# Clustered attention on one core: the softmax shift as one rounded row, its transposes at other slots

## The edit

Each row maximum is kept as one value: the reduction writes it negated straight into column 0 of `maxcol`, which is now plain fp32, and the value is rounded when ScalarE copies the transposed row into `q1`. The cast, the subtraction and the tile `negmax` are gone, and so is the second extra row of `q1` and `k1`. On TensorE the transposes of head 1 stand at the start of slot 4 and those of the next pair's head 0 at the start of slot 10; ScalarE's copies keep their slots.

```diff
--- before.py
+++ after.py
@@ -62,7 +62,7 @@
 HI1 = (0, D)
 MASK1 = (D, 0)
 MAX1 = (D + G, G)
-ROWS1 = (D + G + 2, P)
+ROWS1 = (D + G + 1, P)
 ROWSA = (D + C, P)
 
 QHI2, QLO2 = (0, D), (D, 0)
@@ -127,8 +127,7 @@
     cwin = sb(attn, "cwin", [P, KC * 4, C])
     cfirst = sb(attn, "cfirst", [P, KC * 4])
     halfmax = sb(attn, "halfmax", [P, 2 * KC, 2])
-    negmax = sb(attn, "negmax", [P, 2, KC])
-    maxcol = sb(attn, "maxcol", [P, 2, KC // 2, 2, G], F32R)
+    maxcol = sb(attn, "maxcol", [P, 2, KC // 2, 2, G])
     attn.close()
 
 
@@ -391,9 +390,9 @@
             pool.memset(f32(q1[i][1][G:2 * G, :]), 0.0).then_inc(rows_set, 1)
             pool.memset(f32(k1[i][1][G:2 * G, :]), 0.0).then_inc(rows_set, 1)
             pool.wait_ge(rows_set, 4 * i + 2)
-            pool.memset(f32(k1[i][1][G:G + 2, :]), 1.0).then_inc(rows_set, 1)
+            pool.memset(f32(k1[i][1][G:G + 1, :]), 1.0).then_inc(rows_set, 1)
             pool.drain()
-            pool.memset(f32(k1[i][0][MAX1[0]:MAX1[0] + 2, :]), 1.0).then_inc(rows_set, 1)
+            pool.memset(f32(k1[i][0][MAX1[0]:MAX1[0] + 1, :]), 1.0).then_inc(rows_set, 1)
         pool.drain()
         pool.wait_ge(rows_set, 8)
 
@@ -420,7 +419,7 @@
 
         def query_masks(q, i):
 
-            pool.memset(f32(q1[i][1][MAX1[1]:MAX1[1] + 2, :]), 0.0).then_inc(parts_pool, 1)
+            pool.memset(f32(q1[i][1][MAX1[1]:MAX1[1] + 1, :]), 0.0).then_inc(parts_pool, 1)
             pool.drain()
             pool.wait_ge(onehot_t_ready, q + 1)
             pool.sem_inc(parts_begun, 1)
@@ -548,8 +547,8 @@
         def max_rows(q, i, h):
             act.wait_ge(maxrow_ready, 2 * q + h + 1)
             for half in range(2):
-                act.activation(q1[i][h][MAX1[h]:MAX1[h] + 2, half * HALF:(half + 1) * HALF],
-                               side[half * G:half * G + 2, 0:HALF], ACT.Copy).then_inc(maxrow_kept, 1)
+                act.activation(q1[i][h][MAX1[h]:MAX1[h] + 1, half * HALF:(half + 1) * HALF],
+                               side[half * G:half * G + 1, 0:HALF], ACT.Copy).then_inc(maxrow_kept, 1)
 
         def exps(p, n, cut):
 
@@ -769,11 +768,11 @@
                       k1[i][h][r, half * HALF:(half + 1) * HALF], start=True, stop=True).then_inc(rough_ready, 1)
 
         def max_rows(q, h):
-            pe.wait_ge(max_step, 6 * q + 3 * h + 3)
+            pe.wait_ge(max_step, 2 * q + h + 1)
             pe.sem_inc(maxrow_begun, 1)
             for t in range(KC // 2):
                 mm = pe.transpose(side[0:2 * G, t * P:(t + 1) * P],
-                                  f32(maxcol[:, h, t, :, :]).rearrange("p a b -> p (a b)"), ident[:, :])
+                                  maxcol[:, h, t, :, :].rearrange("p a b -> p (a b)"), ident[:, :])
             mm.then_inc(maxrow_ready, 1)
 
         def scores(p, i, n, half):
@@ -824,7 +823,6 @@
 
 
             q = p + 1
-            first_pair = isinstance(p, int) and p == 0
             similarities = [(x, t) for x in range(2) for t in range(KC)] if front else []
             for n in range(SLOTS):
                 units = units_of(p, n, back)
@@ -841,6 +839,14 @@
                             sims(q + 1, i, place + 1, *similarities.pop(0))
 
                 even = n % 2 == 0
+                if n == 4:
+                    if front:
+                        pe.wait_ge(onehot_step, 5 * (q + 1) + 2)
+                    max_rows(p, 1)
+                if n == 10 and back:
+                    if front:
+                        pe.wait_ge(q_zeroed, 2 * (q + 1) + 2)
+                    max_rows(q, 0)
                 unit()
                 sim()
                 for half in range(2):
@@ -867,18 +873,6 @@
                                 unit()
                             if n == 7 and front and (chunk, half) == (n, 1):
                                 spread(q + 1, 0)
-
-                            if n == 3 and (chunk, half) == ((n - 1, 1) if first_pair else (n, 0)):
-                                if front:
-                                    pe.wait_ge(onehot_step, 5 * (q + 1) + 2)
-                                max_rows(p, 1)
-                            if chunk == n and half == 0:
-                                if n == 9:
-                                    if front:
-                                        pe.wait_ge(q_zeroed, 2 * (q + 1) + 2)
-                                    max_rows(q, 0)
-                if n == 3 and not cut:
-                    max_rows(p, 1)
 
         pe.sem_inc(scores_ready, GIVEN)
 
@@ -1069,7 +1063,7 @@
         dve.memset(onehot[:, :, :], 0.0)
         dve.memset(onesb[:, :], 1.0)
         dve.memset(has_w[:, :], 0.0)
-        dve.memset(f32(maxcol[:, :, :, :, :]), 0.0)
+        dve.memset(maxcol[:, :, :, :, :], 0.0)
         dve.memset(xt[:, :, 0:1], 0.0).then_inc(setup_dve, 1)
         dve.wait_ge(setup_dve, 1)
         dve.wait_ge(setup_pool, 3)
@@ -1160,14 +1154,9 @@
         def maximum(q, h):
 
             dve.wait_ge(halfmax_ready, UNITS * q + 2 * KC * (h + 1))
-            dve.tensor_reduce(negmax[:, h, :], halfmax[:, KC * h:KC * (h + 1), :], AX.X, ALU.max,
+            tiles = halfmax[:, KC * h:KC * (h + 1), :].rearrange("p (a t) c -> p a t c", a=2)
+            dve.tensor_reduce(maxcol[:, h, :, :, 0].rearrange("p t a -> p a t"), tiles, AX.X, ALU.max,
                               negate=True).then_inc(max_step, 1)
-            tiles = negmax[:, h, :].rearrange("p (a t) -> p t a", a=2)
-            dve.wait_ge(max_step, 6 * q + 3 * h + 1)
-            dve.tensor_copy(maxcol[:, h, :, :, 0], tiles).then_inc(max_step, 1)
-            dve.wait_ge(max_step, 6 * q + 3 * h + 2)
-            dve.tensor_tensor(maxcol[:, h, :, :, 1], tiles, f32(maxcol[:, h, :, :, 0]),
-                              ALU.subtract).then_inc(max_step, 1)
 
         def divide(p, i, n):
```

## The program it belongs to

```python
q_assign = np.argmax(np.einsum('bhsd,hcd->bhsc', q_n, c_n), axis=-1)
k_assign = np.argmax(np.einsum('bhsd,hcd->bhsc', k_n, c_n), axis=-1)
mask = q_assign[:, :, :, None] == k_assign[:, :, None, :]
scores = scale * np.matmul(q, k.transpose(0, 1, 3, 2))
scores = np.where(mask, scores, -1000000000.0)
scores = scores - np.max(scores, axis=-1, keepdims=True)
attn = np.exp(scores)
attn = attn / (np.sum(attn, axis=-1, keepdims=True) + 1e-09)
out = np.matmul(attn, v)
```

## Baseline

| what | value |
|---|---|
| time, median of 3 | 723.72 us (722.31 to 723.76) |
| span of the profiled execution | 719.9 us |
| TensorE matmul busy | 687.6 us, 96% |
| VectorE busy | 405.4 us, 56% |
| ScalarE busy | 303.6 us, 42% |
| GpSimd busy | 261.1 us, 36% |
| 137 to 172 us: TensorE, VectorE, ScalarE, GpSimd busy | 33.61, 30.86, 26.12, 26.28 of 35 us |

### Its profile

How to read it: one execution, slowest core, us unless ns; L and a number is a source line. 1 busy time by engine, 2 the same in 40 slices (tenths; PEclk the granted TensorE clock), 3 DMA queues, 4 the chain that set the end, 5 groups by cost and what they waited for, 6 DMA issues and landing times.

```text
span 719.9 us, 10911 instructions
## 1 busy us (share of the span) xinstructions
PE 687.6 (96%) x3739; PEld 629.2 (87%) x3739; DVE 405.4 (56%) x706; ACT 303.6 (42%) x641; POOL 261.1 (36%) x217
## 2 busy tenths in 40 slices
PE   7799999999999998987999999999999999999998
PEld 6587878778787785787999999998999999999998
DVE  4767798898989799696254553556522131130210
ACT  1366767777768865726152443302121120120210
POOL 6767777777878788350000000139100000000000
PEclk9999999999999999998999999999999999999999
DMA  7011010202020003030000000054000000000000
GB/s 222 1 45 45 23 48 20 67 0 67 0 66 0 22 1 140 26 128 0 1 0 0 0 0 1 11 208 132 1 1 23 22 0 22 22 0 33 11 11 33
DMA packets 23231, 26.16 MB, mean 36 GB/s; under 512 B 13984, under 2 KB 16800, under 8 KB 23200
## 3 DMA queue, kind: packets, MB, share of 16 engines
q1 hardware_dynamic: 23200, 25.76, 11.2%
HBM read 22.61 MB, written 3.15 MB: 36 GB/s over the span
## 4 chain that ended last, share of the span: by engine, by line
PE 78%; DVE 15%; issue 4%; ACT 2%; DMA 1%; POOLq 0%; DVEq 0%; SPq 0%; ACTq 0%
PE ps_s L932 8%; PE ps_s L934 8%; PE ps_v L934 8%; PE ps_s L933 8%; PE ps_v L932 8%; PE ps_v L933 8%; PE ps_v L819 7%; PE ps_x L768 4%; PE ps_s L794 3%; DVE halfmax L1157 3%; PE ps_s L795 3%; DVE sums L1177 2%; PE ps_s L731 2%; PE ps_x L932 2%; PE ps_x L934 2%
## 5 line engine op out<-in xcount | busy, mean ns | idle before, releaser
L1157 DVE TENSOR_REDUCE halfmax<-ps_x 128x1 f32<-128x384 f32 x186 | 99.9, 550 | 27.2 <-PE ps_x L768 26.0
L768 PE MATMUL ps_x<-k,q 128*128 128x384 f32 (+1 forms) x186 | 89.5, 486 | 2.5 <-DVE halfmax L1157 1.4
L464 POOL TENSOR_TENSOR plo<-whole,phi 128x768 fp32r<-128x768 f32 x42 | 79.8, 1900 | 26.4 <-ACT phi L562 22.0
L707 ACT ACTIVATE h2h<-ps_s 128x384 fp32r<-128x384 f32 x48 | 23.6, 492 | 155.3 <-PE ps_s L934 155.3
L819 PE MATMUL ps_v<-probs,vones 128*128 128x384 f32 x216 | 88.2, 498 | 0.6 <-ACT sums L575 0.4
L794 PE MATMUL ps_s<-q,k 128*128 128x384 f32 x192 | 71.7, 374 | 1.6 <-ACT q L551 0.5
L1343 DVE SCALAR_TENSOR_TENSOR h2l<-ps_s,h2h 128x384 fp32r<-128x384 f32 x48 | 26.7, 557 | 74.6 <-ACT h2h L707 74.6
L795 PE MATMUL ps_s<-q,k 98*128 98x384 f32 (+1 forms) x192 | 65.9, 343 | 0.0
L934 PE MATMUL ps_v<-h2h,c2l 128*128 128x384 f32 x192 | 64.1, 334 | 0.0
L932 PE MATMUL ps_s<-uh,c1h 128*128 128x384 f32 x192 | 64.1, 334 | 0.0
L933 PE MATMUL ps_s<-ul,c1h 128*128 128x384 f32 x192 | 64.1, 334 | 0.0
(11 more groups left out here) (175 smaller groups left out, 1781.8 us busy)
## 6 DMA issues: line engine op xcount, KB each, us to landing
stage<-in_w_ch SPq DMA_DIRECT2D x8, 768.0 KB, 4.5
qraw<-in_q_t SPq DMA_DIRECT2D x8, 384.0 KB, 3.3
kraw<-in_k_t SPq DMA_DIRECT2D x8, 384.0 KB, 4.0
vones<-in_v SPq DMA_DIRECT2D x16, 192.0 KB, 2.8
out_t<-result SPq DMA_DIRECT2D x16, 192.0 KB, 1.9
stage<-in_w_k SPq DMA_DIRECT2D x4, 512.0 KB, 3.8
stage<-in_w_v SPq DMA_DIRECT2D x4, 512.0 KB, 3.2
stage<-in_w_tok SPq DMA_DIRECT2D x2, 768.0 KB, 4.5
```

The lines of the kernel that those rows point to most:

```text
L464: pool.tensor_tensor(plo[k % 2][:, :], whole[k % 2][:, :], f32(phi[k % 2][:, :]), ALU.subtract).then_inc(plo_done, 1)
L768: pe.matmul(rough_bank(q, n), q1[i][h][r, t * P:(t + 1) * P], k1[i][h][r, half * HALF:(half + 1) * HALF], start=True, stop=True).then_inc( ...
L1157: dve.tensor_reduce(halfmax[:, n // 2, n % 2:n % 2 + 1], rough_bank(q, n), AX.X, ALU.max).then_inc(halfmax_ready, 1)
```

## Forecast, written ahead of the run

Attention was taken as bound by a chain of waits alternating between TensorE and VectorE. Gains 4.2 + 2.1 + 1.4 + 0.5 less 2.5 us of new waits gave 5.7 us; forecast 718.3 us, range 714.0 to 722.4.

## Timing with the edit

The kernel needs nearly the same time, 0.4% less.

The changed kernel takes 720.21 us (median of 20 runs, 716.44 to 723.15) where the kernel before takes 723.52 us (20 runs, 720.97 to 726.21). The ratio is 0.996 with a 95% interval of 0.9947 to 0.9974: faster by 0.4%.

The account below looks back on a forecast made before the run.

Parts of the forecast that it names:

- the waits removed: TensorE's stops before the transposes in attention: 4.2 us on the zeroing, 2.1 and 1.4 us, and 0.5 us at the start.
- the new waits: TensorE waiting for ScalarE's two copies after the later transposes: 0.2 us on each of 14 places, 2.5 us in all.
- the vanished wait for the query zeroing: TensorE's wait before the transposes while VectorE zeroes queries; without the subtraction and with later transposes, 4.2 us should vanish.
- way to the other side: Copies end about 0.6 us late at all 14 places, exponentials late too: 8 us lost against 8 gained, or 726 us; slower 0.06.
- 2.1 us of waits for the subtraction: Part of TensorE's 5.5 us waiting on VectorE's subtraction, besides 3.38 us at the last maximum; counted as gain.
- 1.4 us at the last maximum: TensorE reaches the last maximum's transposes early, so only the cast and the subtraction are saved there, about 1.4 us.
- 0.5 us "at the start": Saving at the start of attention, put at about 0.5 us.
- VectorE's relief: Some 0.5 to 2 us per maximum; may give a little more on the chain, or be swallowed by other subtractions meeting GpSimd's.

## Afterwards

### Why the prediction was right in direction and range, and where its sum was wrong

The forecast was 718.3 us, within 714.0 to 722.4, faster; measured were 720.21 us against 723.52, a ratio of 0.996 (0.9947 to 0.9974). The range held the time, but the gain was 3.3 us where the sum said 5.7 and the forecast time meant 5.4, and the reason given for it was half wrong. That the range held is partly luck: the waits removed were put too high and the new waits too low, and what made up for a part of it had no number in the sum.

**The main cause of the outcome.** The change is faster because a six-column subtraction is gone that VectorE ran behind head 0's maximum while GpSimd subtracted beside it: it took 1.62 to 1.74 us in the four steady pairs where it takes 0.17 us alone. This half of the change is worth more than the whole. With the one reduction, and the transposes at their old places, a pair takes 32.21 us instead of 33.53, and the kernel 717.83 us against 722.39. A cast and a subtraction put back behind head 0's maximum bring back 33.4 to 33.5 us in just the three pairs in which one of them was held, and leave 32.17 us in the pair in which neither was. Two reductions put back in their place were not held, and three of four pairs stayed at 32.1 to 32.3 us. Both kernels keep the single extra row, so the row taken away is not the cause.

The Trainium skill, page "SBUF — State Buffer", section "Who interferes with whom", says that a VectorE instruction with two SBUF inputs contends with a GpSimd instruction that reads SBUF, that the port pair the two share is an exclusive lock, and that the order of issue decides which of them is blocked. The trace agrees: GpSimd's subtraction started at 163.89 us and took 1.82 us, VectorE's started at 163.99 us and ended at 165.73 us, while the reductions, which have one input, took 0.15 to 0.17 us at all 16 maxima, though 13 of them started while a GpSimd instruction ran.

**The later slots are a loss, not a part of the gain.** The prediction credited the vanished wait for the query zeroing, a VectorE instruction behind the subtraction, to both parts of the change. Moved alone, with the cast and the subtraction kept, the transposes no longer wait for the zeroing either, but the kernel takes 724.84 us against 722.39, ratio 1.0037: TensorE stands at the rough matmuls instead, 4.4 us where it was 1.1. In these pairs a wait that is stepped over comes back at the next instruction that needs VectorE. With the one reduction in place the later slots cost 0.56 us a pair (32.77 against 32.21), of which about 0.46 belong to slot 10.

**The term for the new waits was too small.** The prediction put 0.2 us on each of 14 places, which is 2.8 us, and took 2.5 us for all. The traces show 4.2 us in 15 places for ScalarE's copies, against 0.5 before, and 1.9 us for exponentials, against 0.4: 5.2 us more. The size for the copies was near (0.28 us a place, against 0.2). What was missed is that the exponentials stand behind the copies on ScalarE, which has idled 1.74 us for the transposes, and come late as well; the prediction named this only in its way to the other side.

**One wait was counted twice.** The prediction added up 4.2 us of waits for the zeroing, 2.1 us of waits for the subtraction, 1.4 us at the last maximum and 0.5 us at the start. The 5.5 us of waits for the subtraction in the trace before are two places, 3.38 us at the last maximum and 2.12 us at the first. The sum took the 2.1 us as removable and added 0.5 us "at the start", which is the same place. There 2.12 us became 1.72, so 0.4 us; at the last maximum 3.38 became 1.60, so 1.8 us against the 1.4 forecast. The waits removed are 4.2 + 1.8 + 0.4 = 6.4 us, not 8.2, and with 5.2 us of new ones the waits that show come to 1.2 us. The two traces differ by 2.7 us. In the four steady pairs 3.0 us were won, and of them 4.2 us of waits gone less 2.5 us of new ones, so 1.7 us, show as idle time of TensorE. The listing of waits leaves the other 1.3 us out: TensorE's whole idle time between the marks fell from 4.90 us to 2.65, so by 0.5 us more than the listed waits, and its busy time from 129.20 us to 128.43, by 0.8 us, with 706 matmul records in both. The prediction said that a part of TensorE's work is stretched by waits and that VectorE's relief may give more, but gave it no number.

**The strongest way to the other side came in kind, not in size.** It had the copies end 0.6 us late at each of 14 places, with the exponentials late behind them, and the time at 726 us. Both waits came, but the longest for the copies was 0.8 us and their mean 0.28.

### What to carry to other kernels

A tiny instruction is not priced by its median: look at its maximum, and at what the neighbour engine does at that moment. Here a subtraction of six columns took up to 1.74 us, as long as the GpSimd instruction beside it had still to run, and four such meetings cost 5.3 us of the kernel's time (4 times 1.32), more than the whole change won.

Where two engines feed each other, as here, a wait that is stepped over by moving the waiting instruction later need not be won; here it showed at the next handover, and whoever waits behind the moved instruction (here ScalarE's copies and exponentials) pays for the delay. Judge such a change by the period between marks that no variant moves, and take its parts apart: here the half that removed work was better alone than with the half that moved it.

### What the runs showed of the hardware that was not expected

A meeting with GpSimd costs what GpSimd's instruction has left, and whether it comes hangs on hundredths of a microsecond. In the kernel before, the subtraction took 0.24 us at 148.23 us, 1.22 us at 63.90 us and 1.74 us at 163.99 us, and each time it ended 0.02 to 0.03 us behind the GpSimd instruction that had started first. With the cast and the subtraction put back, the subtraction that started at 100.91 us, 0.01 us ahead of GpSimd's, took 0.17 us, and the cast that started at 199.74 us, 0.01 us behind it, took 1.85 us. So a cast, with one input, can be held too: where it read every second column it took 0.34 to 1.85 us at 11 of 16 places in two kernels, while the cast of the kernel before never took more than 0.17 us at 16 places, 10 of which began beside a running GpSimd instruction. Reductions of the same size were never held, at 16 places in each of the eight kernels, and in 16 more instances that one of them added. After an instruction is removed, the next two-input instruction may be the one that meets GpSimd: with two reductions put back, the product of output and reciprocal sums took 1.95 us in one pair.

The first pair was slower in the one trace of each kernel with one row. From the second group of counting matmuls to the third it took 25.2 us before and 25.4 us with only the slots moved, but 27.2 us after the change, 28.7 with one row and the old slots, and 27.3 to 29.3 in the four others. The rows of the granted clock show TensorE at full clock from 10 to 35 us in the trace before and at half (1.2 of 2.4 GHz) in the trace after, yet its matmuls took 0.52 us at 34 to 37 us in both, so these rows of the page do not tell the two apart. The difference starts at 40 us, behind a wait for the landing of a key load, 0.69 us before and 1.32 us with one row and the old slots:

```profile
40.37 0.42 PE L794 MATMUL ps_s<-q,k 128*128 128x384 f32 x1
40.63 0.34 PE L795 MATMUL ps_s<-q,k 98*128 98x384 f32 x1
```

```profile
40.24 0.67 PE L793 MATMUL ps_s<-q,k 128*128 128x384 f32 x1
40.70 0.52 PE L794 MATMUL ps_s<-q,k 97*128 97x384 f32 x1
```

Before the change the matmuls behind that wait took 0.34 us, as they do where the granted clock is full; with one row and the old slots they took 0.52 us, and the granted clock was 0.50 from 40 to 45 us and 0.85 from 45 to 50. In the trace after the change they took 0.34 us too, until 40.6 us, and then became slow as well, with a granted clock of 0.66 from 40 to 45 us. So part of the gain was given back in the first pair, 2 to 4 us in these traces. The cause is open. The wait for the load alone does not explain it: with two reductions put back TensorE did not wait there, and its matmuls took 0.52 us all the same.

In the trace after the change an earlier start, by 1.5 us at the second group, made up for most of this loss. The start is not the change's doing: the three kernels with instructions put back differ only behind the first maximum, at about 31 us, and reach the first group of counting matmuls at 16.73, 16.74 and 15.28 us.
